# Low part of g, last 64 outputs: half matmuls with 64 weight columns in place of 128

### What is the reference?

```python
out = np.einsum('hk,bskhg->bshg', w, x_unf)      # 7 taps, 8 heads
h = x @ w_in                                     # first network: 192 -> 2048
g = h * np.clip(h + 3.0, 0.0, 6.0) / 6.0
x = g @ w_out                                    # 2048 -> 192
h = x @ w_in                                     # second network
g = np.where(h > 0.0, h, np.exp(np.minimum(h, 0.0)) - 1.0)
x = g @ w_out
```

### What does the change do?

The matmuls of g_lo into `acc_b` use columns 0 to 63 of `wout_b` and write rows 0 to 63 of `acc_b`. The product of g_lo with the low weights is no longer formed. In `both_products` the last four matmuls into `acc_b` change their order, and in `second_product` those of g_hi move behind those of g_lo, so that the one that ends the accumulation writes all 128 rows.

```diff
             def out_b_part(m, g, acc, c, term, r):
 
-                x = (g_hi, g_lo)[term]
-                return nc.tensor.matmul(acc_b[acc][:, :], wout_b[m][HALVES[r], g * CPG + c, :],
+
+                x, n = ((g_hi, 2 * DB), (g_lo, DB))[term]
+                return nc.tensor.matmul(acc_b[acc][0:n, :], wout_b[m][HALVES[r], g * CPG + c, 0:n],
                                         x[HALVES[r], g % PARTS, c * TOK:(c + 1) * TOK],
                                         start=g == 0 and c == 0 and term == 0 and r == 1,
-                                        stop=g == GROUPS - 1 and c == 1 and term == 1 and r == 0)
+                                        stop=g == GROUPS - 1 and c == 1 and term == 0 and r == 0)
...
@@ second_product
                     nc.tensor.matmul(acc_a[acc][:, :], wout_lo_a[m][:, f, :], x, start=False, stop=False)
-                    nc.tensor.matmul(acc_b[acc][:, :], wout_b[m][:, f, :], x, start=False, stop=False)
                 pe.wait_ge(lo_ready, base + g + 1)
...
                     nc.tensor.matmul(acc_a[acc][:, :], wout_hi_a[m][:, f, :], x, start=False, stop=end)
-                    mm = nc.tensor.matmul(acc_b[acc][:, :], wout_b[m][:, f, :], x, start=False, stop=end)
+                    nc.tensor.matmul(acc_b[acc][0:DB, :], wout_b[m][:, f, 0:DB], x, start=False, stop=False)
+                for c in range(CPG):
+                    f = g * CPG + c
+                    mm = nc.tensor.matmul(acc_b[acc][:, :], wout_b[m][:, f, :],
+                                          g_hi[:, g % PARTS, c * TOK:(c + 1) * TOK], start=False, stop=f == CHUNKS - 1)
                 mm.then_inc(parts_used, 1)
...
@@ both_products
                 out_b_part(om, og, acc, 0, 0, 0)
                 in_rest(m, g, src, 2, 1, stop=True)
-                out_b_part(om, og, acc, 1, 0, 0)
+                out_b_part(om, og, acc, 0, 1, 0)
                 in_a(m, g, src, 0, 0, 1)
-                out_b_part(om, og, acc, 0, 1, 0)
+                out_b_part(om, og, acc, 1, 1, 0)
                 in_a(m, g, src, 0, 1, 1)
-                out_b_part(om, og, acc, 1, 1, 0).then_inc(parts_used, 1)
+                out_b_part(om, og, acc, 1, 0, 0).then_inc(parts_used, 1)
                 in_a(m, g, src, 0, 2, 1).then_inc(h_ready, 1)
```

### What does the profiler show before the change?

The page is one execution under the profiler, slowest core; times in us unless marked ns, Lnnn a source line. Parts: engine busy times, 40 slices in busy tenths (PEclk is TensorE's granted clock), DMA queues, the critical chain, the costliest instruction groups (busy, mean ns, idle before and its releaser), DMA issues.

```text
span 1174.5 us, 23913 instructions
## 1 busy us (share of the span) xinstructions
PE 1144.5 (97%) x9680; PEld 1007.3 (86%) x9680; DVE 919.3 (78%) x969; ACT 628.6 (54%) x674; POOL 48.6 (4%) x36
## 2 busy tenths in 40 slices
PE   3999999999999999999999999999999999999998
PEld 2777888888888888888888888888888888888887
DVE  7988787877878778787887878778787787876766
ACT  3665554555555555554655546555555555545544
POOL 3443000000000000000000000000000000000000
PEclk9999999999999999999999999999999999999999
DMA  4320010010000100000010100100000010000000
GB/s 147 96 64 19 1 32 1 0 31 0 31 0 0 31 0 31 0 16 16 0 31 0 31 0 0 31 0 31 0 0 31 0 31 0 9 5 5 11 2 27
DMA packets 14760, 22.48 MB, mean 19 GB/s; under 512 B 1424, under 2 KB 5520, under 8 KB 14736
## 3 DMA queue, kind: packets, MB, share of 16 engines
q1 hardware_dynamic: 14592, 22.12, 6.0%
q10 hardware_dynamic: 144, 0.01, 0.0%
HBM read 15.83 MB, written 6.29 MB: 19 GB/s over the span
## 4 chain that ended last, share of the span: by engine, by line
PE 94%; DVE 4%; ACT 1%; issue 1%; DMA 0%; ACTq 0%
PE h_ps L520 29%; PE acc_a L534 29%; PE acc_b L542 20%; PE h_ps L527 15%; DVE conv_a L360 1%; DVE hidden L407 1%; DVE conv_b L360 1%; DVE g_lo L416 1%; ACT hidden L277 0%; DMA taps<-tap_w 0%; DVE in_lo_a L448 0%; PE acc_a L582 0%; PE acc_b L591 0%; PE acc_a L590 0%; PE acc_a L583 0%
## 5 line engine op out<-in xcount | busy, mean ns | idle before, releaser
L287 ACT CAST g_hi<-hidden 128x1024 fp32r<-128x1024 f32 x256 | 269.1, 1051 | 371.6 <-DVE hidden L412 244.7
L416 DVE TENSOR_TENSOR g_lo<-hidden,g_hi 128x1024 fp32r<-128x1024 f32 x256 | 317.1, 1239 | 127.5 <-ACT g_hi L287 127.3
L520 PE MATMUL h_ps<-in_hi_a,win_hi_a 64*128 64x512 f32 x1012 | 398.6, 394 | 6.4 <-issue 1.7
L534 PE MATMUL acc_a<-g_hi,wout_hi_a 64*128 64x512 f32 x1012 | 398.6, 394 | 0.0
L534 PE MATMUL acc_a<-g_hi,wout_lo_a 64*128 64x512 f32 x1012 | 397.9, 393 | 0.0
L520 PE MATMUL h_ps<-in_lo_a,win_hi_a 64*128 64x512 f32 x1012 | 397.9, 393 | 0.0
L520 PE MATMUL h_ps<-in_hi_a,win_lo_a 64*128 64x512 f32 x1012 | 397.8, 393 | 0.0
L534 PE MATMUL acc_a<-g_lo,wout_hi_a 64*128 64x512 f32 x1012 | 317.5, 393 | 0.0
L542 PE MATMUL acc_b<-g_hi,wout_b 64*128 64x512 f32 x1012 | 317.5, 393 | 0.0
L542 PE MATMUL acc_b<-g_lo,wout_b 64*128 64x512 f32 x1012 | 317.5, 393 | 0.0
L407 DVE SCALAR_TENSOR_TENSOR hidden<-hidden,h_ps 128x1024 f32<-128x1024 f32 x128 | 156.2, 1220 | 81.0 <-ACT hidden L277 80.8
(11 more groups left out here) (66 smaller groups left out, 1215.1 us busy)
## 6 DMA issues: line engine op xcount, KB each, us to landing
xwin_a<-x_win SPq DMA_DIRECT2D x16, 259.0 KB, 2.7
xwin_b<-x_win SPq DMA_DIRECT2D x16, 259.0 KB, 2.9
raw_in<-w_in SPq DMA_DIRECT2D x8, 512.0 KB, 4.8
out_t<-out_a SPq DMA_DIRECT2D x16, 256.0 KB, 2.9
raw_out<-w_out SPq DMA_DIRECT2D x8, 384.0 KB, 3.3
out_t<-out_b SPq DMA_DIRECT2D x16, 128.0 KB, 2.3
taps<-tap_w ACTq DMA_DIRECT2D x1, 7.0 KB, 2.4
```

The source lines that it names most:

```text
L287: nc.scalar.copy(g_hi[:, g % PARTS, :], hidden[:, g % 2, :]).then_inc(hi_ready, 1)
L416: nc.vector.tensor_tensor(g_lo[:, g % PARTS, :], hidden[:, g % 2, :], g_hi[:, g % PARTS, :].bitcast(F32), ALU.subtract).then_inc(lo_ready, 1)
L520: return nc.tensor.matmul(bank(g, c), w[HALVES[r], columns(g, c)], x[HALVES[r], :], start=start, stop=c == 0 and r == 1 and term == 2)
L534: return nc.tensor.matmul(acc_a[acc][:, :], w[HALVES[r], g * CPG + c, :], x[HALVES[r], g % PARTS, c * TOK:(c + 1) * TOK], start=g == 0 and ...
```

### How long did it take before?

| | |
|---|---|
| time, median of 3 runs | 1176.57 us (1176.09 to 1176.84) |
| profiled execution | 1176.34 us, span 1174.5 us |
| TensorE matmul busy | 1144.5 us, 97% of the span |
| TensorE weight load busy | 1007.3 us, 86% |
| VectorE, ScalarE busy | 919.3 us (78%), 628.6 us (54%) |
| granted TensorE clock from 40 us on | 1.00 in every stretch read |
| chain of waits that ended last | TensorE 94%, VectorE 4%, ScalarE 1% |

### What was predicted before the run?

The prediction took TensorE to bound the kernel; tile switches of 430 us, about 380 us with 0.05 us off each short load, plus some 1 us for the last three rounds, gave about 1,580 us, range 1,170 to 1,640 us.

### What happened to the run time?

About level: a run takes 0.22% less time than it did.

| | before | after |
|---|---|---|
| time, median of 14 runs each | 1176.55 us (1176.01 to 1176.84) | 1174.03 us (1173.45 to 1174.20) |
| span of the profiled execution | 1174.5 us | 1172.0 us |
| TensorE matmul busy | 1144.5 us | 1142.4 us |
| VectorE, ScalarE busy | 919.3, 628.6 us | 919.3, 628.7 us |

The ratio is 0.9978, with a 95% interval of 0.9971 to 0.9986: 2.5 us faster, 0.22%. The forecast was 1,580 us.

A forecast was written before the change was run, and what follows sets the result against it.

The forecast's parts named there:

- TensorE is the bound, and no matmul or streamed column goes: Whole kernel: TensorE never idle in the steady stretch, 1710 half matmuls in 200 us; the change shortens only the load.
- The shorter load is worth nothing or little: g_lo half matmuls into acc_b: the 185 ns load already fits under a slot of 234 ns, so shortening it gains little.
- The short matmuls carry the mark 64*64: g_lo half matmuls into acc_b: with 64 outputs their tile shape is 64*64, between neighbours that stay 64*128.
- The change from 64*128 to 64*64 costs what 128*128 to 64*128 does: Four switches at each of two places a round: 0.33 us a step, 1.7 us more a round, 430 us in all.
- A short matmul can't run beside its full neighbour: Alternating places in both_products: if the shapes clash, four steps cost 1.32 us where four halves cost 0.47 us now.
- The sum: Whole kernel: 430 us of switches, about 380 with 0.05 us off each short load, some 1 us for the last rounds: 1,580 us.
- The other side: Whole kernel: tiles stay compatible and loads hidden, so 1,176 us, or 1,166 us if four slots each lost 10 ns.
- The chances: Whole kernel's time: faster 0.15, within 0.2% 0.27, slower 0.58.

### Why was the prediction wrong?

The forecast was 1,580 us, some 400 us slower; the kernel became 2.5 us faster. The main cause of the measured outcome: a half matmul (one on 64 of the array's 128 rows) with fewer than 128 weight columns shortens the chain of its own half of the rows by about 5 ns on average, and each half has two of them among the 19 of a round. A round is one pass of `both_products`, 38 half matmuls, and there are 253. The round fell from 4450.9 to 4441.3 ns, which over 253 rounds is 2.4 of the measured 2.5 us. With one short (narrower) half matmul in each half the round was 4.9 ns shorter, with two 9.6, with twelve 57.7. The new order of the matmuls with all weights 128 columns wide took 1176.09 us beside 1176.13, nothing gained.

- **TensorE is the bound, and no matmul or streamed column goes.** This held. TensorE was busy in all of the 200 us stretches read from 300 to 1100 us, before and after.
- **The shorter load is worth nothing or little, as 185 ns fit under a slot of 234 ns.** This held in size: 0.22%. But that a load is hidden does not settle the time. The loads lay under the matmul ahead of them before and after, and still the slot, the distance from one matmul of a half to the next, changed: it was 234.3 ns (4450.9 / 19) before and 233.8 on average after. The Trainium skill, TensorE: Matmul & The Clock Gate, section Back-to-back issue gap, gives N / 2.4 + 2.5 ns as the isolated gap, 216 ns for 512 columns; the trace shows 18 ns more, and a short matmul takes back about 5 of them.
- **The short matmuls carry the mark 64*64.** This held. But the mark only repeats the columns of the operand (with 72 columns it read 64*72), so it says nothing of a mode.
- **The change from 64*128 to 64*64 costs what 128*128 to 64*128 does.** This is the step that failed, and the whole 400 us hung on it. It took a price that the trace showed for a change of rows, 0.33 us from start to start, and put it on a change of columns, for which the trace had no row: 1.7 us a round, 430 us in all. Measured, that term is nothing, as the round got 9.6 ns shorter. After the change the alternating matmuls start 0.03 us apart in the two halves and 0.23 us apart from pair to pair, and the loads are fetched ahead. In the last groups 128*128 to 128*64 and back is 0.23 us too, while 64*128 to 128*128 still is 0.32. (For the rows the price was even read short: the matmul behind the change comes 0.34 us later again, so one change costs some 0.2 us.) The Trainium skill, TensorEngine Tiling (Array Packing), section Key Properties, says that changing the tiling mode drains TensorE, and its section Available Configurations lists 64x128 and 64x64 apart. For the columns the trace shows no drain, 0.23 us from pair to pair, either because the array was never set to another mode or because this change needs none; no run tells which. The section Key Properties also says that tiles work independently, loads and matmuls in parallel, and with that the trace agrees: full and short stream 0.03 us apart, and with short matmuls in one half alone that half ran 0.43 us ahead.
- **A short matmul can't run beside its full neighbour.** This followed from the step before and fell with it: that neighbour starts 0.03 us away.
- **The sum.** By its own terms it gives about 1,608 us, or 1,558 us with the 0.05 us taken off for each short load; 1,580 is neither, but lies between them. The miss doesn't come from this.
- **The other side: 1,176 us, or 1,166 us if four slots each lost 10 ns.** The time came out at 1174.0, between the two. It named no mechanism for the 10 ns, and called them a guess. The term was mis-sized as well: a short matmul saves about 5 ns, not 10, and only in its own half, so four of them give 10 ns a round and not 40. With the two of one half alone short the kernel took 1176.25 us, no gain, as the full half set the round.
- **The chances.** 0.58 for slower rested on one analogy, and faster, which came, had 0.15. The range from 1,170 to 1,640 us holds the measured time only because it was drawn around both outcomes; that says nothing for the mechanism behind 1,580, and the 1,166 us of the other side lay below it.

What stays open is why it is 5 ns. With four short matmuls a round it doesn't follow the length of the load: 120 columns (load 178 ns) gave 1173.49 us and 32 columns (105 ns) 1173.43 us, where full loads take 185 ns and the kernel 1176 us. With 24 short matmuls a round it took 1165.38 us with 120 columns and 1162.77 us with 64, but there the two halves also stood differently to each other. Nor does the saving sit at the short matmul alone: the two distances behind the short pair are 231.8 and 232.0 ns, in place of 234.3. Load and matmul always got narrower together, so which of the two gives the time was not told apart.

### What carries over to other kernels?

A price read at one kind of change (here the rows of the array in use) is no price for another kind; when a forecast of hundreds of microseconds hangs on one analogy, look for a row of the very case, and where there is none keep the likeliest time near the sum that the other rows carry. When TensorE works in two row halves, shorten both: the longer chain of the two sets the time. Where some weight columns are of no use, leaving them out can give a few nanoseconds for each matmul even if every load is hidden (here about 5 ns).

### What did the runs show of the hardware that was not expected?

- The width of the weights can alternate from matmul to matmul (128 and 32, 64, 72 or 120 columns) without a gap, and loads are still fetched ahead of time. A change between 64 and 128 rows costs some 0.2 us: the step to the first matmul behind it takes 0.32 to 0.33 us and the next one 0.34, against 0.23 each.
- Matmuls on opposite halves of the rows need not start in the order of the program: with short ones in one half alone, that half ran 0.43 us ahead of the other, past full matmuls that the program puts before it.
- With four short matmuls a round the whole step lies between 120 and 128 columns: with loads of 128 alone the matmuls of a half pass 234.3 ns apart, and a load of 120, 7 ns shorter, brings the same gain as one of 32. A round with four short ones was 11.4 ns shorter at 120, 72 and 32 columns and 9.6 at 64; that small difference is not explained.
- The record of a load lasts 105, 132, 138, 178 and 185 ns for 32, 64, 72, 120 and 128 columns, 0.83 ns a column over a constant part of some 78 ns. The Trainium skill, TensorE: Matmul & The Clock Gate, section LDWEIGHTS (loading the stationary operand), gives the number of columns over 1.2, which is 0.83 ns a column: the slope agrees, and the constant part comes on top in these records.
